# Reordering the preparation of a stage, the interleaved feed-forward pieces and the operand splits of a fused recurrence and two feed-forward layers

**Trace summary.** How to read it: one execution, slowest core, us unless ns; L and a number is a source line. 1 busy time by engine, 2 the same in 40 slices (tenths; PEclk the granted TensorE clock), 3 DMA queues, 4 the chain that set the end, 5 groups by cost and what they waited for, 6 DMA issues and landing times.

```text
span 1531.1 us, 37390 instructions
## 1 busy us (share of the span) xinstructions
PE 1388.8 (91%) x16320; PEld 1195.3 (78%) x16320; DVE 782.5 (51%) x1137; ACT 486.1 (32%) x861; POOL 397.7 (26%) x731
## 2 busy tenths in 40 slices
PE   3187879899898989999979999999999999999999
PEld 2176757777777877778767899899899998899898
DVE  7836637767767677554565543333333333333333
ACT  1032334444544544455554312121121212121111
POOL 0525447548448356440010101010010101010000
PEclk9996689999999989999999999999999999999999
DMA  5545554764754846542533301001010101000011
GB/s 145 120 107 123 140 135 103 177 159 113 194 139 119 198 115 149 140 123 68 159 116 120 126 6 38 1 1 38 1 39 0 39 1 38 1 1 1 1 48 56
DMA packets 143718, 130.06 MB, mean 85 GB/s; under 512 B 98628, under 2 KB 113988, under 8 KB 142532
## 3 DMA queue, kind: packets, MB, share of 16 engines
q1 hardware_dynamic: 111364, 92.93, 23.2%
q10 hardware_dynamic: 32192, 34.74, 8.6%
HBM read 107.19 MB, written 20.45 MB: 83 GB/s over the span
## 4 chain that ended last, share of the span: by engine, by line
PE 72%; DVE 11%; issue 5%; DMA 4%; POOL 4%; ACT 3%; SPq 2%; ACTq 0%; DVEq 0%; POOLq 0%
PE bank L739 31%; PE bank L747 21%; PE bank L779 6%; DVE CI L845 2%; POOL LU L1287 2%; PE bank L783 2%; POOL PROD L1285 2%; PE bank L573 1%; PE bank L711 1%; PE bank L560 1%; DMA LN<-blocks_scratch 1%; PE bank L716 1%; DVE KBT L856 1%; PE bank L676 1%; ACT GH L1182 1%
## 5 line engine op out<-in xcount | busy, mean ns | idle before, releaser
L747 PE MATMUL bank<-UC,HH 128*128 128x320 f32 x1536 | 345.6, 309 | 1.4 <-DVE X L1029 1.4
L1241 ACT ACTIVATE HH<-bank 128x512 fp32r<-128x512 f32 x192 | 114.1, 598 | 523.6 <-PE bank L739 523.6
L739 PE MATMUL bank<-XC_hi,UC 128*128 128x512 f32 x768 | 270.4, 392 | 1.2 <-DVE HL L1054 1.2
L1054 DVE SCALAR_TENSOR_TENSOR HL<-bank,HH 128x512 fp32r<-128x512 f32 x192 | 132.0, 691 | 254.6 <-ACT HH L1241 254.4
L747 PEld LDWEIGHTS bank<-UC,HH 128*128 128x128 f32 x1536 | 258.6, 188 | 3.8 <-DVE X L1029 1.8
L747 PE MATMUL bank<-UC,HL 128*128 128x320 f32 x768 | 237.0, 309 | 0.0
L1303 POOL TENSOR_TENSOR UC<-RAWC,UC 128x2816 fp32r<-128x2816 f32 x8 | 50.1, 6258 | 657.8 <-ACT UC L1209 657.8
L1033 DVE SCALAR_TENSOR_TENSOR X<-bank,P,X 128x320 f32<-128x320 f32 x168 | 92.5, 551 | 171.5 <-PE bank L747 171.5
L739 PEld LDWEIGHTS bank<-XC_hi,UC 128*128 128x128 f32 x768 | 144.1, 188 | 32.5 <-DVE HL L1054 1.5
L739 PE MATMUL bank<-XB_hi,U1B 128*128 128x512 f32 x384 | 148.8, 428 | 22.7 <-DVE XB_lo L937 15.3
L1287 POOL TENSOR_TENSOR LU<-LU,PROD 128x30 f32<-128x30 f32 (+4 forms) x330 | 161.1, 488 | 25.8
(11 more groups left out here) (112 smaller groups left out, 2571.4 us busy)
## 6 DMA issues: line engine op xcount, KB each, us to landing
U1R<-in_wb ACTq DMA_DIRECT2D x46, 384.0 KB, 3.3
U2R<-in_wb ACTq DMA_DIRECT2D x46, 320.0 KB, 3.8
RAWC<-in_wc SPq DMA_DIRECT2D x8, 1408.0 KB, 6.2
KBT<-in_kb SPq DMA_DIRECT2D x24, 416.0 KB
RV<-in_rv SPq DMA_DIRECT2D x12, 832.0 KB
VU<-in_vn SPq DMA_DIRECT2D x12, 640.0 KB
LN<-blocks_scratch SPq DMA_DIRECT2D x24, 256.0 KB, 4.0
CT<-in_w SPq DMA_DIRECT2D x24, 211.2 KB
```

The lines of the kernel that those rows point to most:

```text
L739: t = pe.matmul(bank[i][:, :], lhs, rhs, start=n == 0, stop=n == len(pairs) - 1)
L747: t = pe.matmul(bank[i][:, 0:DM], g[:, f, cols], wt, start=f == 0 and n == 0, stop=f == n_f - 1 and n == 2)
L1054: dve.scalar_tensor_tensor(out=HL[step % 2][:, f, :], in0=bank[i][:, :], scalar=0.0, in1=HH[step % 2][:, f, :].bitcast(F32), op0=ALU.max, ...
L1241: act.activation(HH[step % 2][:, f, :], bank[i][:, :], ACT.Relu).then_inc(hh_c, 1)
```

**Timings so far.**

- median of 3 runs: 1529.98 us
- the profiled execution's own time: 1532.89 us
- its span: 1531.1 us
- mean granted TensorE clock: 0.967
- TensorE matmuls busy: 1388.8 us, 91%
- weight loads (beside the matmuls): 1195.3 us
- VectorE / ScalarE / GpSimd busy: 782.5 / 486.1 / 397.7 us
- DMA: 130.06 MB, mean 85 GB/s

**Computes.**

```python
# r, k, v, w, a, b: (4, 8, 768, 40) float32
for t in range(S):
    y[:, :, t] = einsum('bhd,bhde->bhe', rt, state)
    Sa = einsum('bhde,bhe->bhd', state, at)
    state = state * wt[:, :, None, :] - einsum('bhd,bhe->bhde', Sa, bt) + einsum('bhd,bhe->bhde', vt, kt)
x = y.transpose(0, 2, 1, 3).reshape(3072, 320)
# first feed-forward layer, w_in (320, 2048), w_out (2048, 320)
x = square(maximum(x @ w_in, 0)) @ w_out
# second: 4 experts, w1 (320, 1024), w2 (1024, 320) each
p = domain_probs / (domain_probs.sum(-1, keepdims=True) + 1e-9)
out = sum(p[:, e:e+1] * (maximum(x @ w1[e], 0) @ w2[e]) for e in range(4))
```

**Modification.** In a stage (all of `stage(j)` for j from 2 on) the second half of the next-but-one stage's preparation (scan, reciprocals, scale, turning of keys, scores of x = 1) moves back: the scan stands behind `attend(j, 0)`, the reciprocals behind `scores` and `output(j, 0)`, the scores behind `solve(j, 1)`. `save` and `bring` of the next stage's inverse move one step forward. `LAG` goes from 5 to 6, so every piece stands one step later in its stage and 38 instead of 37 pieces are left behind the recurrence. There the first unit of the second layer is split from the 13th piece on instead of the 15th, and the three splits of x stand ahead of pieces 16, 24 and 32 instead of 12, 20 and 28. GpSimd's subtraction for a unit, 128 x 2816, is made in 8 parts of 352 columns, for all 8 units, and who waits for it waits for 8 counts.

```diff
-        LAG = 5
+        LAG = 6
         N_PIECES = 4 * NG
+
+        UNIT_PARTS = 8
...
                 update(j, 0)
                 if new_block:
                     split_x(j // 2 - 1)
+                between()
+                if ahead:
+                    turn_kb(j + 2, 0)
+                between()
+                attend(j, 0)
                 if ahead:
                     scan(j + 2, 1)
                 between()
                 if ahead:
-                    turn_kb(j + 2, 0)
+                    scores(j + 2, 0)
                     reciprocal(j + 2, 1, 0)
                 between()
-                attend(j, 0)
+                output(j, 0)
+                if ahead:
+                    reciprocal(j + 2, 1, 1)
+                store_y(j, 0)
                 between()
-                if ahead:
-                    scores(j + 2, 0)
-                    reciprocal(j + 2, 1, 1)
-                between()
-                output(j, 0)
+                right_sides(j, 1)
                 if ahead:
                     scale(j + 2, 1)
                 between()
                 if ahead:
                     turn_kb(j + 2, 1)
-                store_y(j, 0)
-                between()
-                right_sides(j, 1)
-                between()
-                if ahead:
-                    scores(j + 2, 1)
                 if following:
                     save(j + 1)
                 between()
                 solve(j, 1)
+                if following:
+                    bring(j + 1)
+                between()
                 if ahead:
+                    scores(j + 2, 1)
                     save_blocks(j + 2)
                 if j + 3 < NJ:
                     load_keys(j + 3, 0)
                     load_keys(j + 3, 1)
                 between()
                 update(j, 1)
-                if following:
-                    bring(j + 1)
                 between()
                 attend(j, 1)
...
-            left = N_PIECES - made
-            for n in range(left):
+            first = made
+            while made < N_PIECES:
+                n = made - first
                 if n == 1:
                     split_x(NS - 1)
-                if n == 14:
-                    first_unit()
                 if n % 8 == 0 and n < 32:
                     load_xs(n // 8)
-                if n % 8 == 4 and 8 < n < 32:
-                    split_xs(n // 8 - 1)
+                if made % 4 == 2 and 12 <= n < 16:
+                    first_unit()
+                if made % 8 == 2 and 8 < n < 40:
+                    split_xs((n - 9) // 8)
                 fill()
...
                         if f == 0 and blk == 0:
                             pe.wait_ge(unit_hi, u + 1)
-                            pe.wait_ge(unit_lo, u + 1)
+                            pe.wait_ge(unit_lo, UNIT_PARTS * (u + 1))
...
             def unit(u):
                 n = u % 2
                 pool.wait_ge(unit_hi, u + 1)
-                pool.tensor_tensor(UC[n][:, 1, :], RAWC[:, :], UC[n][:, 0, :].bitcast(F32),
-                                   ALU.subtract).then_inc(unit_lo, 1)
+                for part in range(UNIT_PARTS):
+                    cols = slice(part * UC_N // UNIT_PARTS, (part + 1) * UC_N // UNIT_PARTS)
+                    pool.tensor_tensor(UC[n][:, 1, cols], RAWC[:, cols], UC[n][:, 0, cols].bitcast(F32),
+                                       ALU.subtract).then_inc(unit_lo, 1)
...
             def load_unit(u):
                 if u:
-                    sp.wait_ge(unit_lo, u)
+                    sp.wait_ge(unit_lo, UNIT_PARTS * u)
```

**Predicted.** TensorE was taken to set the time, losing it only where it waits for VectorE. The terms 10 + 4 - 2 + 6 + 1.5 + 2 - 1.6 gave about 20 us, so 1510; the forecast was 1511 us, between 1500 and 1523.

**After the run.** New time over old: 1.0119, so slower.

The changed kernel takes 1548.97 us (median of 4 runs, 1546.22 to 1551.66) against 1530.03 us before: a ratio of 1.0119, 95% interval 1.0091 to 1.0147. It is slower by about 18 us. The profiled execution took 1546.22 us.

The account below looks back on a forecast made before the run.

Parts of the forecast that it names:

- the later pieces: In the recurrence: one more step between VectorE's burst and the first matmul reading XB_lo takes back 10 of 13.8 us.
- The clock's term: In the recurrence: about 4 us of granted clock, lost behind the idle stretches at XB_lo, comes back.
- spreading the second preparation out: In a stage: removes nothing from VectorE's sum; some bursts meet other waits (GM, KBT), charged at 2 us.
- the split subtraction: Behind the recurrence: GpSimd's unit subtraction in eight parts lets VectorE in between, giving 6 us and 1.5 us back.
- the moved x splits: Behind the recurrence: moving x splits away from weight splits returns 2 of the 4.0 us of U1B waits.
- one piece more: One piece more falls behind the recurrence, at a loss of 1.6 us.
- the strongest way to the other side: Later scores delay block save, GpSimd's inversion and next corners; nine stages wait some 3 us more: 1537 us; slower 0.06.

**Why the prediction was wrong.**

The forecast was 1511 us, faster by about 19; the kernel took 1548.97 us, slower by 18 (ratio 1.0119, 1.0091 to 1.0147).

**The main cause is the place of `bring`, which the forecast did not price at all.** `bring` is the step in which ScalarE and SyncE wait until GpSimd's inverse for the next stage is stored, and then issue the loads that fetch it. The change moved it from behind `update(j, 1)` to behind `solve(j, 1)`, two steps of the stage earlier (the description of the change says one), while the inverse comes from GpSimd, whose pace the change does not quicken. With `bring` alone put back, and everything else of the change kept, the kernel took 1524.28 us (ratio to the kernel before 0.9956, 0.9936 to 0.9975): 25 us less. That is still only 6 us ahead of the kernel before, and not 20: the steps below say why.

With only ScalarE's part put back the kernel took 1535.67 us, 13 us less than with all of it early; SyncE's part, put back after it, is worth the other 11 us (1535.67 to 1524.28 us). The parts were not put back in the other order, and the three times come from separate sets of runs, each beside the kernel before.

- ScalarE takes its queue in order and stands in `bring`, 5.75 us in the stage at 320 us and up to 8.6 in others. The evictions of pieces and the weight splits behind it are late.
- How SyncE's part costs its 11 us is seen only in part. `save_blocks`, the store that feeds GpSimd's next inversion, moved from ahead of `bring` to behind it, but the load of these blocks was not issued later for it: 14.9 us after GpSimd's last copy, 14.8 with `bring` put back (means of eight stages). That load took longer, 8.2 us from its issue to GpSimd's start instead of 5.3, and the inversions' period was 61.6 us a stage instead of 59.0 (59.3 before the change). With only ScalarE's part put back it was 15.0 us to the issue, 6.7 from there, and a period of 60.3. Why the load took longer no run shows.

In the profiled executions most of the loss is not idle time. Up to the last state update the changed kernel lost 20 us (754.89 against 734.66 us): TensorE was idle 7 us more, and busy 13 us more at a lower granted clock (611.9 to 624.8 us, with one piece less of work; over the whole execution the clock was 0.958 against 0.967). With `bring` put back it was busy 609.1 us there, and the clock was 0.967 again (0.958 to 0.964 in all four runs of the changed kernel, 0.965 to 0.972 in all eight with `bring` put back).

That GpSimd's inverse is what `bring` waits for is shown by leaving out 11 of the 30 steps of the inversion: the changed kernel fell to 1516.46 us, by 32.5, the kernel before only to 1519.69, by 10.

**Step: the later pieces give back 10 of the 13.8 us that TensorE waited for XB_lo (the low part of x), and 4 us of clock.** The wait did go, wholly. The gain did not come: the shift of the pieces alone, on the kernel before, took 1535.60 us (1.0024, 0.9995 to 1.0053). What stood in its place were 16.9 us of waits for GM (VectorE's eviction in `attend`), behind a ScalarE that stood in `bring` for 30.7 us in eight, and 8.8 us for KBT (the scaled keys), where the two had been 6.2 us before; the chain of waits then led through GpSimd's inversion for 34% of the stretch from 240 to 740 us. The forecast counted a wait as time that can be taken back without asking what ends next: the kernel before had an inversion whose last copy started 8 to 14 us ahead of the second state update of its stage, behind which `bring` stands (321.13 against 329.76 us at one), and with the shift it was 3 to 7.5 us ahead in six of eight (381.25 against 384.24 us in one). From that copy to `bring`'s first load on SyncE 5.3 to 10.6 us passed there, so ScalarE came to `bring` too early. The clock's term about came with the shift alone: over the whole run TensorE was busy 3.0 us less (1388.8 to 1385.8 us), and up to the last state update the clock was 0.94 instead of 0.93; but it was idle 8.6 us more there. In the changed kernel the clock there fell to 0.92.

**Step: spreading the second preparation out brings nothing by itself and costs 2 us in other waits.** It had the wrong sign. With the old order of a stage and the rest of the change the kernel took 1530.78 us (0.9995, 0.9972 to 1.0019); with the scan, the reciprocals, the scaling and the key turning of x = 1, the store of y and the right sides in their new steps as well, but scores, saves and `bring` in their old ones, 1523.01 (0.9945, 0.9922 to 0.9969). The spread, with these neighbours, is worth some 8 us and is the part of the change that pays most. Which of these steps does it was not tried.

**Step: behind the recurrence 6 us and 1.5 us come back by the split subtraction and 2 us by the moved x splits, and one piece more costs 1.6 us.** Mis-sized. The mechanism is what the trace shows: beside GpSimd's 6.14 us subtraction for a unit a VectorE split took 5.62 us, and beside the eight parts (9.83 us in all) no VectorE instruction takes more than 1.70 us, and TensorE's wait of 6.2 us there became 1.45. A VectorE split of that shape takes 0.29 us with no subtraction beside it, and this one ended when the subtraction did (787.9 against 787.8 us). The Trainium skill, page "SBUF — State Buffer", section "SBUF: two separate sides", calls the pair of ports that the two engines share an exclusive lock, held for the whole instruction, which a VectorE instruction with two SBUF inputs needs. The trace agrees: the split has two, and waited; four evictions with one input in PSUM, beside the next unit's subtraction, took 2.48 us together, 0.62 each. TensorE's waits for U1B (weights of a piece) fell from 4.0 to 0.7 us, more than the 2 us forecast. But the forecast saw one wait and not the next: the unit's 1408 KB load now stands beside a load of U2R (the next piece's weights), for which ScalarE waits 4.91 us and TensorE 3.9. The splits and the parts together are worth 4.8 us (1535.60 without them, 1530.78 with them; the intervals overlap) instead of 9.5; in the profiled executions what stands behind the last state update took 789.5 us instead of 796.4, with the piece more in it.

**Step: the strongest way to the other side, in which the later scores push the block save, the inversion and the corners back.** The right loop and direction, with the wrong cause: with `bring` back in its old step, the scores and saves put back as well changed 1524.28 to 1523.01 us, nothing that can be measured. It was given 3 us more in each of nine stages and 1537 us, and any slower outcome a chance of 0.06; the period of the inversions did grow by 2.3 us a stage, and the time reached 1548.97. ScalarE's standing in `bring` was not in it.

What stays open: with the shorter inversion the changed kernel is only 3 us ahead of the kernel before, and its recurrence alone is still 6 us behind (last state update at 725.12 us against 718.70). TensorE's waits from 240 to 740 us add up to 28.4 us there and to 29.3 in the kernel before with the same cut, at granted clocks of 0.96 and 0.98. One part of it is seen: `bring` stands one step behind `save`, and SyncE waits some 3 us a stage for the store (24.4 us in eight). How much the change would be worth with both the short inversion and the late `bring` was not tried. Fewer steps on GpSimd also leave VectorE freer (315.8 us for 441 instructions instead of 322.5), which the cut does not separate. The 4.8 us behind the recurrence rest on intervals that overlap. What lowered the granted clock up to the last state update, beyond the waits themselves, was not isolated.

**What to carry to other kernels.**

Where every engine takes one list of steps in order, moving a step that waits for a slower engine's result moves a wait into all that stands behind it: look for each moved wait when its producer is done, not only where the consumer needs it. Before a wait is counted as a gain, see which other wait ends a few us later; here, with the pieces one step later and nothing else changed, 13.8 us of waits for XB_lo went away and waits for GM and KBT grew from 6.2 to 25.7 us, since the inversion on GpSimd had only 8 to 14 us in hand. Waits alone do not tell the loss: of the 20 us lost in the recurrence 13 were matmuls that ran longer at a lower granted clock. And where a queue's order is suspected, compare the times of issue and of landing one by one: here the load that restarts the inversion was issued as early as before and landed later, in 6.8 us instead of 4.0.

**What the runs showed of the hardware.**

A VectorE subtraction of 128 x 128 took 5.62 us beside one GpSimd subtraction of 128 x 2816 (6.14 us), and 1.03 us beside eight of 128 x 352, which together took 9.83 us there; five later units, with VectorE less busy, took 7.26 to 7.28 us for their eight parts, against a median of 6.27 us in one. Splitting the GpSimd instruction lets VectorE in between, and GpSimd pays for it.
